# Fused cluster attention, expert layer and final feed-forward layer on one core: values read from the loaded tile, and low parts of the final weights in another order

## The chip, the cores and the metric

The program runs on one core of one Trainium2 chip. The metric is the device time of one execution in microseconds, taken as the median of several runs. Beside it there is one profiled execution, from which all rows below come.

## What is computed

Attention over 2 x 8 heads of 768 tokens with 64 elements, in which a query sees only keys of its own cluster; then a layer of 8 experts of which each token takes the best 2; then a final feed-forward layer with a maximum of three products.

```
mask = q_assign[:, :, :, None] == k_assign[:, :, None, :]      # nearest of 16 centroids
scores = np.where(mask, scale * np.matmul(q, k.transpose(0, 1, 3, 2)), -1000000000.0)
attn = np.exp(scores - scores.max(-1)) ; attn /= attn.sum(-1) + 1e-09
x = np.matmul(attn, v)                       # (2, 8, 768, 64) -> (1536, 512)
...
for e in range(8):                           # moe_w1: 512 x 1024, moe_w2: 1024 x 512
    h = np.maximum(x[mask] @ w1[e], 0.0)     # tokens that have e among their two
    out[mask] += top2_w[mask, k, None] * (h @ w2[e])
...
h = np.maximum(np.maximum(x @ w1, x @ w2), x @ w3)             # 512 x 768 each
return h @ w_out                                               # 768 x 512
```

## The kernel before

Every engine has its own program, written out by hand with semaphores; there is no scheduler. A product of two float32 matrices is made of three products of high and low parts: ACT rounds the high part (`..._hi`), DVE subtracts it from the original and so gets the low part (`..._lo`), and PE multiplies (`split_matmul`, L827 to L829).

**Attention.** The 16 heads are taken in 8 pairs; head `2u` uses the buffers with `h = 0`, head `2u+1` those with `h = 1`. A pair has 12 slots, each one block of 128 queries: PE makes scores two slots ahead (L743, L745), DVE takes the row maximum (L1308), ACT the exponential (L1025), PE transposes the probabilities (L774), ACT and DVE copy half of them each (L1054, L1328), and after slots 3, 7 and 9 of a pair and slot 1 of the next one PE multiplies half a head's probabilities by the values (`half_outputs`, L791, counted by `s_pv`). Between these, each next head is prepared: DVE marks the clusters (L1274 to L1284) and makes `q_low` and `k_low` (L1251, L1257), GpSimd doubles the high parts (`double_high`, L590, L594), copies the values from `vals` to `v_rows` (`copy_v`, L582) by adding a tile of zeros, and adds the gate logits (`add_logits`, L606). SP's queue loads q, k and v of later heads (`next_pair`): the next values of a buffer as soon as GpSimd has copied the last ones (`s_vsp`).

**Routing**, then **19 expert tiles** of 256 or 128 rows. The last tile has 128 rows (`small` with `after = 0`). In it PE multiplies the first layer, waits for ACT's copy of the rows, turns them back (`turn_h`, L882), turns two blocks of marks (L907) and runs the second layer. Meanwhile the weights of the final layer are split: parts `(i, half)` with i = 0, 1, 2 for its three first matrices and 3 for `ffn_out` (`ffn_high`, L1103 on ACT; `ffn_low`, L1475 on DVE). `combine_first` (L1556 to L1563, DVE) adds up the gathered expert rows of the first 256 tokens, PE turns them (L933), ACT takes the high part (L1176), DVE the low part (`combined_low`, L1578).

**Final layer**, 6 groups of 256 tokens. PE's first group waits for both parts of the rows, for `s_fmx` (the counter of DVE's maxima, which is raised by 2 at the start since both buffers are free) and, matrix by matrix, for the weights' parts:

```
                    pe.wait_ge(s_fc1, GC * g + gc + 1)
                    pe.wait_ge(s_fmx, GC * g + gc + 1)
                    for i in range(3):
                        ...
                        if gc == 0:
                            pe.wait_ge(s_fh, 2 * i + 2)
                            pe.wait_ge(s_fl, 2 * i + 2)
```

## Time and profile before

| | before |
|---|---|
| median of 3 runs (lowest, highest) | 942.58 us (942.33, 942.74) |
| the profiled execution's own time | 938.38 us |
| its span, first to last instruction | 936.6 us |
| busy share PE, DVE, ACT, GpSimd | 93%, 63%, 52%, 17% |
| mean granted clock of PE | 0.976 |

The attention takes the first 305 us of the span, the routing up to about 335, the expert tiles up to 709, and the final layer the rest from 721. A mean granted clock of 1 would be 2.4 GHz all the time. The profiled execution's own time is 4.2 us below the median of the runs shown.

### The profile page before, as it was taken

Reading aid. Unit: us, or ns where it says so; the run is one execution under the profiler, and the core shown is the slowest. Engines: PE = TensorE matmul, PEld = TensorE weight load, DVE = VectorE, ACT = ScalarE, POOL = GpSimd, SP = SyncE. Lnnn points to the kernel's source line nnn. Section 1 sums busy time; section 2 is a strip of 40 time slices with the busy share of each in tenths; the row PEclk is TensorE's granted clock in tenths of the full one; section 3 lists DMA queues with packets and bytes.
Section 4 is the critical chain, followed back from the end, with each engine's and each line's share of the span. In section 5 each row is a group of like instructions: output and inputs, shape, how many; then the busy total and the mean of one; then the engine's idle time right before and its main releaser. Section 6 shows DMA issues by size and latency. Waiting matters only on the chain.

```text
span 936.6 us, 17302 instructions
## 1 busy us (share of the span) xinstructions
PE 872.7 (93%) x5783; PEld 755.0 (81%) x5783; DVE 594.5 (63%) x929; ACT 485.6 (52%) x842; POOL 157.0 (17%) x162
## 2 busy tenths in 40 slices
PE   4999999999999169999999999999996999999998
PEld 3768777777776158998989989898884999999997
DVE  4887887887886848767667576676758323323321
ACT  3777777777776327647556475564645111111111
POOL 2322332232230012011020110201103011011000
PEclk9999999999999569999999999999997999999999
DMA  5112112112100469978779687796775022022000
GB/s 117 27 43 52 42 38 54 42 27 66 42 1 17 136 211 307 319 225 292 245 230 306 224 262 265 234 296 216 249 295 157 13 67 62 5 68 67 1 23 23
DMA packets 119662, 125.62 MB, mean 134 GB/s; under 512 B 45521, under 2 KB 90705, under 8 KB 119633
## 3 DMA queue, kind: packets, MB, share of 16 engines
q1 hardware_dynamic: 112944, 102.69, 35.2%
q0 software_dynamic: 6688, 22.55, 7.4%
q8 instruction: 17, 0.28, 0.1%
q14 instruction: 13, 0.10, 0.0%
HBM read 110.80 MB, written 14.42 MB: 134 GB/s over the span
## 4 chain that ended last, share of the span: by engine, by line
PE 83%; DVE 10%; issue 4%; DMA 1%; ACT 1%; DVEq 0%; SPq 0%; POOL 0%; ACTq 0%; POOLq 0%
PE ps L827 20%; PE ps L829 19%; PE ps L828 19%; PE ps L791 6%; PE ps L774 5%; PE ps L743 3%; PE ps L745 3%; PE ps L719 2%; PE ps L820 2%; PE ps L708 2%; DVE probsT L1328 1%; PE ps L705 1%; DVE negmax L1308 1%; DVE crank L1274 1%; DVE ffn_w_lo L1475 1%
## 5 line engine op out<-in xcount | busy, mean ns | idle before, releaser
L1456 DVE TENSOR_TENSOR w_lo<-raw,w_hi 128x1024 fp32r<-128x1024 f32 x152 | 182.7, 1223 | 72.1 <-ACT w_hi L1086 71.4
L1086 ACT CAST w_hi<-raw 128x1024 fp32r<-128x1024 f32 x152 | 156.3, 1051 | 49.8 <-PE ps L829 49.7
L827 PE MATMUL ps<-xT_hi,ffn_w_hi 128*128 128x256 f32 x432 | 123.0, 285 | 3.5 <-DVEq L1587 3.5
L828 PE MATMUL ps<-xT_lo,ffn_w_hi 128*128 128x256 f32 x432 | 122.9, 285 | 0.0
L829 PE MATMUL ps<-xT_hi,ffn_w_lo 128*128 128x256 f32 x432 | 122.9, 284 | 0.0
L1308 DVE TENSOR_REDUCE negmax<-ps 128x1 f32<-128x768 f32 x96 | 91.6, 954 | 35.0 <-PE ps L745 30.1
L827 PE MATMUL ps<-xT_hi,w_hi 128*128 128x256 f32 x384 | 109.6, 285 | 2.5 <-DVE xT_lo L1464 1.9
L828 PE MATMUL ps<-xT_lo,w_hi 128*128 128x256 f32 x384 | 109.4, 285 | 0.0
L829 PE MATMUL ps<-xT_hi,w_lo 128*128 128x256 f32 x384 | 109.3, 285 | 0.0
L827 PE MATMUL ps<-w_hi,hT_hi 128*128 128x512 f32 x248 | 98.2, 396 | 0.0
L1025 ACT ACTIVATE probs<-ps,negmax 128x768 f32<-128x768 f32 x96 | 86.7, 903 | 21.8 <-DVE negmax L1308 18.0
L829 PE MATMUL ps<-w_hi,hT_lo 128*128 128x512 f32 x248 | 96.7, 390 | 0.0
L828 PE MATMUL ps<-w_lo,hT_hi 128*128 128x512 f32 x248 | 96.6, 389 | 0.0
L1187 ACT COPY h_one<-ps 128x256 f32<-128x256 f32 x36 | 13.4, 373 | 156.3 <-PE ps L829 156.3
L774 PE MATMUL ps<-cst,probs 128*128 128x128 f32 x576 | 82.7, 277 | 4.9 <-DVE probsT L1328 4.8
L827 PEld LDWEIGHTS ps<-xT_hi,ffn_w_hi 128*128 128x128 f32 x432 | 83.7, 194 | 4.1 <-issue 3.9
L828 PEld LDWEIGHTS ps<-xT_lo,ffn_w_hi 128*128 128x128 f32 x432 | 83.6, 194 | 0.2
L829 PEld LDWEIGHTS ps<-xT_hi,ffn_w_lo 128*128 128x128 f32 x432 | 83.6, 194 | 0.0
L827 PEld LDWEIGHTS ps<-xT_hi,w_hi 128*128 128x128 f32 x384 | 74.5, 194 | 3.5 <-issue 3.0
L743 PE MATMUL ps<-k_top,q_top 80*128 80x384 f32 x192 | 74.4, 388 | 2.1 <-ACT k_top L1007 1.5
L774 PEld LDWEIGHTS ps<-cst,probs 128*128 128x128 f32 x576 | 65.6, 144 | 11.4 <-DVE probsT L1328 7.3
L828 PEld LDWEIGHTS ps<-xT_lo,w_hi 128*128 128x128 f32 x384 | 74.5, 194 | 0.4
(196 smaller groups left out, 1670.3 us busy)
## 6 DMA issues: line engine op xcount, KB each, us to landing
raw<-in_moe_w SPq DMA_DIRECT2D x152, 512.0 KB, 4.6
expert_out<-y_sb POOLq DMA_DIRECT2D x12, 512.0 KB, 3.6
f_raw<-in_ffn_w SPq DMA_DIRECT2D x3, 1536.0 KB, 13.9
qk<-in_q SPq DMA_DIRECT2D x16, 192.0 KB, 2.8
qk<-in_k SPq DMA_DIRECT2D x16, 192.0 KB, 3.2
vals<-in_v SPq DMA_DIRECT2D x16, 192.0 KB, 3.3
x<-x_pair SPq DMA_DIRECT2D x8, 384.0 KB, 3.1
out<-y_sb SPq DMA_DIRECT2D x6, 512.0 KB, 2.8
```

The lines of the kernel that those rows point to most:

```text
L708: mm = pe.matmul(bank[:, t * 2 * C:(t + 1) * 2 * C], qkT[h][:, t * P:(t + 1) * P], centT[:, bass.ds(head, 1), :].rearrange("p a c -> p (a ...
L743: pe.matmul(score_bank(i)[:, half, :], q_top[h][:, t * P:(t + 1) * P], k_top[h][:, at], start=True, stop=False)
L745: mm = pe.matmul(score_bank(i)[:, half, :], q_hl[h][:, t * P:(t + 1) * P], k_lh[h][:, at], start=False, stop=True)
L774: mm = pe.transpose(pt_bank[:, bank, kt * P:(kt + 1) * P], probs[:, i % 2, (bank * HT + kt) * P:(bank * HT + kt + 1) * P], ident)
L791: mm = pe.matmul(pv_bank[half * D:(half + 1) * D, 0:HALF], v_rows[g // 2][:, kt, :], probsT[:, g % 2, kt, :], start=(kt < 2), stop=(kt >= ...
L827: pe.matmul(dst, a_hi, b_hi, start=first, stop=False)
L828: pe.matmul(dst, a_hi, b_lo, start=False, stop=False)
L829: return pe.matmul(dst, a_lo, b_hi, start=False, stop=last)
L1025: act.activation(probs[:, i % 2, :].rearrange("p (a n) -> p a n", a=2), score_bank(i), ACT.Exp, bias=negmax[:, i % 2:i % 2 + 1], accum_out ...
L1086: act.copy(w_part(0, c), raw[:, c, :]).then_inc(s_split_a, 1)
L1308: dve.reduce_max(negmax[:, i % 2:i % 2 + 1], score_bank(i), AX.XY, negate=True).then_inc(s_negmax, 1)
L1456: dve.tensor_tensor(w_part(1, c), raw[:, c, :], w_part(0, c).bitcast(F32), ALU.subtract).then_inc(s_split_d, 1)
```

## The change

1. GpSimd's copy of the values is dropped, with its tiles and its semaphore. PE's value matmuls read the loaded tile `vals` and wait for its load. SP loads the next values of a buffer only when PE's value matmuls have read it for the last time.
2. In the last expert tile, PE turns the two blocks of marks before the second half of the rows, not after it.
3. Of the eight halves of the final layer's weights, the fourth, `(1, 1)`, is moved: on ACT from ahead of the last expert rows' copy to behind it, on DVE from ahead of `combine_first` to behind it, ahead of `combined_low(0)`.
4. DVE raises `s_fmx` and `s_fyd` at the start of the expert stage, not behind all low parts.

```
-        v_rows = [sb(f"v_rows{h}", [P, QT, D], at=attn) for h in range(2)]
...
+            def second_values(u):
+                sp.wait_ge(s_pv, 4 * u + 2)
+                load_v(1, 2 * u + 1)
+
             def next_pair(u):
...
                 load_qk(0, 2 * u + 2)
-                sp.wait_ge(s_vsp, 2 * u + 1)
-                load_v(0, 2 * u + 2)
+                if not first:
+                    second_values(u)
...
                 load_qk(1, 2 * u + 3)
                 if not first:
                     store_x(u - 1)
-                sp.wait_ge(s_vsp, 2 * u + 2)
-                load_v(1, 2 * u + 3)
+                sp.wait_ge(s_pv, 4 * u + 4)
+                load_v(0, 2 * u + 2)
...
+            second_values(PAIRS - 1)
             store_x(PAIRS - 2)
...
                 double_high(1, 2 * u + 1)
-                copy_v(1, 2 * u + 1, u)
                 if not isinstance(u, int) or u:
                     add_logits(1, u - 1)
                 if not last:
                     double_high(0, 2 * u + 2)
-                    copy_v(0, 2 * u + 2, u + 1)
                 add_logits(0, u)
...
-                pe.wait_ge(s_vsp, 2 * u + g // 2 + 1)
+                pe.wait_ge(s_v[g // 2], 16 * (u + 1))
...
-                    mm = pe.matmul(pv_bank[half * D:(half + 1) * D, 0:HALF], v_rows[g // 2][:, kt, :],
+                    mm = pe.matmul(pv_bank[half * D:(half + 1) * D, 0:HALF], vals[g // 2][:, kt, :],
...
                 turn_next(after, loaded)
-                turn_h(i, h, 1)
                 if not after:
                     pe.wait_ge(s_lhot, 2)
                     for t in range(2):
                         mm = pe.transpose(xp_bank(0)[:, t * P:(t + 1) * P], last_hot[:, t, :], ident)
                     mm.then_inc(s_lsp, 1)
+                turn_h(i, h, 1)
...
                     act.wait_ge(s_split_d, 8 * TILES + 8)
-                    for i in (0, 1):
-                        ffn_high(i, 0)
-                        ffn_high(i, 1)
+                    ffn_high(0, 0)
+                    ffn_high(0, 1)
+                    ffn_high(1, 0)
...
+            ffn_high(1, 1)
             ffn_high(2, 0)
...
             dve.sem_inc(s_yd, 1)
+            dve.sem_inc(s_fmx, 2)
+            dve.sem_inc(s_fyd, 1)
...
                 if last:
-                    for i in (0, 1):
-                        ffn_low(i, 0)
-                        ffn_low(i, 1)
+                    ffn_low(0, 0)
+                    ffn_low(0, 1)
+                    ffn_low(1, 0)
...
             combine_first()
+            ffn_low(1, 1)
             combined_low(0)
             for i in (2, 3):
                 ffn_low(i, 0)
                 ffn_low(i, 1)
-            dve.sem_inc(s_fmx, 2)
-            dve.sem_inc(s_fyd, 1)
```

How the instructions stand on DVE between the last expert tile and the first group of the final layer, before the change (the low parts are L1475, `combine_first` L1556 to L1563, `combined_low` L1578):

```order
L1475 TENSOR_TENSOR ffn_w_lo<-f_raw,ffn_w_hi 128x1536 x4
L1556 TENSOR_SCALAR y<-y,first_gate 128x512
L1559 SCALAR_TENSOR_TENSOR y<-y,first_gate 128x512
L1556 TENSOR_SCALAR y<-y,first_gate 128x512
L1559 SCALAR_TENSOR_TENSOR y<-y,first_gate 128x512
L1563 SCALAR_TENSOR_TENSOR y<-ps,last_gate,y 128x512 x2
L1578 TENSOR_TENSOR xT_lo<-ps,xT_hi 128x512 x2
L1475 TENSOR_TENSOR ffn_w_lo<-f_raw,ffn_w_hi 128x1536 x2
L1475 TENSOR_TENSOR ffn_out_lo<-f_raw,ffn_out_hi 128x1536 x2
```

The same place of the changed kernel, where these lines have the numbers L1470, L1551 to L1558 and L1573:

```order
L1470 TENSOR_TENSOR ffn_w_lo<-f_raw,ffn_w_hi 128x1536 x3
L1551 TENSOR_SCALAR y<-y,first_gate 128x512
L1554 SCALAR_TENSOR_TENSOR y<-y,first_gate 128x512
L1551 TENSOR_SCALAR y<-y,first_gate 128x512
L1554 SCALAR_TENSOR_TENSOR y<-y,first_gate 128x512
L1558 SCALAR_TENSOR_TENSOR y<-ps,last_gate,y 128x512 x2
L1470 TENSOR_TENSOR ffn_w_lo<-f_raw,ffn_w_hi 128x1536
L1573 TENSOR_TENSOR xT_lo<-ps,xT_hi 128x512 x2
L1470 TENSOR_TENSOR ffn_w_lo<-f_raw,ffn_w_hi 128x1536 x2
L1470 TENSOR_TENSOR ffn_out_lo<-f_raw,ffn_out_hi 128x1536 x2
```

One of the four low parts ahead of the combined rows now stands behind them, and ahead of the two low parts of the turned rows.

SP's queue in the loop over the middle pairs, before (in the waits, `misc_bank_full` is `s_mfull` and `v_rows_ready` is `s_vsp`):

```order
L475 ISA [waits misc_bank_full]
L475 DMA qk<-in_q 128x6x64
L475 DMA qk<-in_k 128x6x64
L507 REGISTER_ALU
L479 DMA vals<-in_v 128x6x64 [waits v_rows_ready]
L509 REGISTER_ALU
...
L499 DMA x<-x_pair 128x6x128
L479 DMA vals<-in_v 128x6x64 [waits v_rows_ready]
```

And in the changed kernel (`outT_in_psum` is `s_pv`):

```order
L473 ISA [waits misc_bank_full]
L473 DMA qk<-in_q 128x6x64
L473 DMA qk<-in_k 128x6x64
L501 ISA
L477 ISA [waits outT_in_psum]
L477 DMA vals<-in_v 128x6x64
...
L497 DMA x<-x_pair 128x6x128
L516 REGISTER_ALU
L477 DMA vals<-in_v 128x6x64 [waits outT_in_psum]
```

The two loads of values keep their places in the queue. What they wait for is now PE's last reading of the buffer, and the first of them fills buffer 1 for the running pair, the second buffer 0 for the next one.

## Rows read from the trace of the kernel before

**Rows 1.** The page: busy us, share of the span and instructions of each engine.
```profile
PE 872.7 (93%) x5783; PEld 755.0 (81%) x5783; DVE 594.5 (63%) x929; ACT 485.6 (52%) x842; POOL 157.0 (17%) x162
```

**Rows 2.** Waits of PE, 40 to 300 us: total, times, longest.
```profile
PE ps L774 <- DVE probsT L1328: 4.4, 8, 0.7
```

**Rows 3.** Timeline of PE, two of the slots that waited: start, duration, [idle before].
```profile
103.20 0.55 PE L774 MATMUL ps<-cst,probs 128*128 128x128 f32 x3 [0.46 <-DVE probsT L1328]
281.05 0.55 PE L774 MATMUL ps<-cst,probs 128*128 128x128 f32 x3 [0.68 <-DVE probsT L1328]
```

**Rows 4.** Timeline of DVE and GpSimd in a head without such a wait and two with.
```profile
82.33 0.95 DVE L1251 SCALAR_TENSOR_TENSOR q_hl<-qkT,q_top 64x768 fp32r<-64x768 f32 x1
82.34 1.82 POOL L582 TENSOR_TENSOR v_rows<-vals,zeros 128x384 f32<-128x384 f32 x1 [0.26 <-POOL k_top L594]
99.88 1.00 POOL L582 TENSOR_TENSOR v_rows<-vals,zeros 128x384 f32<-128x384 f32 x1 [0.27 <-POOL k_top L594]
100.37 1.32 DVE L1251 SCALAR_TENSOR_TENSOR q_hl<-qkT,q_top 64x768 fp32r<-64x768 f32 x1
109.47 0.29 POOL L606 TENSOR_TENSOR gl<-gl,gl_head 128x48 f32 x1 [7.63 <-DVE gl_head L1299]
277.79 1.75 DVE L1251 SCALAR_TENSOR_TENSOR q_hl<-qkT,q_top 64x768 fp32r<-64x768 f32 x1
```

**Rows 5.** One line, DVE's L1283: shortest, median, longest; its first; PE behind it.
```profile
L1283 DVE TENSOR_TENSOR qk<-crank,cbest x16: 257/1019/1329, 14.4 to 274.3; 128x96 f32<-128x96 f32 x16
...
14.37 0.55 DVE L1283 TENSOR_TENSOR qk<-crank,cbest 128x96 f32<-128x96 f32 x1
...
15.14 1.50 PE L727 MATMUL ps<-cst,qk 128*80 128x128 f32 x6 [2.79 <-DVE qk L1284]
```

**Rows 6.** One tile, vals: time to landing; PE's value matmuls of one buffer.
```profile
DMA to landing us min/median/max: 3.1/3.3/6.9
...
61.32 2.16 PE L791 MATMUL ps<-probsT,v_rows 128*64 128x384 f32 x12
...
85.27 2.16 PE L791 MATMUL ps<-probsT,v_rows 128*64 128x384 f32 x12
```

**Rows 7.** Timeline from the last expert tile to the final layer: DVE, ACT, PE.
```profile
702.29 0.66 PE L882 MATMUL ps<-cst,h_rows 128*128 128x128 f32 x4 [0.69 <-ACT h_rows L1133]
705.26 6.77 DVE L1475 TENSOR_TENSOR ffn_w_lo<-f_raw,ffn_w_hi 128x1536 fp32r<-128x1536 f32 x4 [0.96 <-ACT ffn_w_hi L1103]
711.94 0.48 DVE L1556 TENSOR_SCALAR y<-y,first_gate 128x512 f32<-128x512 f32 x1
714.55 1.41 DVE L1563 SCALAR_TENSOR_TENSOR y<-ps,last_gate,y 128x512 f32<-128x512 f32 x2
716.02 1.97 PE L933 MATMUL ps<-cst,y 128*128 128x128 f32 x8 [4.09 <-DVE y L1563]
717.79 0.69 DVE L1578 TENSOR_TENSOR xT_lo<-ps,xT_hi 128x512 fp32r<-128x512 f32 x1 [1.83 <-ACT xT_hi L1176]
718.64 0.69 DVE L1578 TENSOR_TENSOR xT_lo<-ps,xT_hi 128x512 fp32r<-128x512 f32 x1 [0.16 <-ACT xT_hi L1176]
718.51 2.85 ACT L1103 CAST ffn_out_hi<-f_raw 128x1536 fp32r<-128x1536 f32 x2
721.52 0.55 PE L827 MATMUL ps<-xT_hi,ffn_w_hi 128*128 128x256 f32 x1 [3.53 <-DVEq L1587]
```

**Rows 8.** GpSimd's last gather for `combine_first`; DMA issues: us to landing.
```profile
704.83 0.95 POOL L645 DMA_INDIRECT y<-expert_out,safe_at  x1 [0.30 <-issue]
...
y<-expert_out,safe_at POOLq DMA_INDIRECT x4, 3.6
```

**Rows 9.** Window: length, busy us (count) of PE, PEld, DVE, ACT, POOL; granted clock, DMA.
```profile
721.50:725.00 3.50, 3.48 (x17) 3.50 (x18) 3.50 (x3) 0.00 (x0) 2.89 (x3) 0.52 0.46 124
```

**Rows 10.** Timeline of PE where the granted clock rises.
```profile
724.85 0.28 PE L827 MATMUL ps<-xT_hi,ffn_w_hi 128*128 128x256 f32 x1
724.97 0.28 PE L828 MATMUL ps<-xT_lo,ffn_w_hi 128*128 128x256 f32 x1
```

More of the change, by code:

```diff
@@ L270, in cluster_attention_moe_ffn @@
         s_low = sem("qkT_low_parts_ready")
-        s_vsp = sem("v_rows_ready")
         s_fold = sem("fold_ready")
@@ L575, in _ @@
                                zeros[:, 0:1].unsqueeze(2).to_broadcast([P, H, D]), ALU.add).then_inc(s_fold, 1)
-            def copy_v(h, head, count):
-                pool.wait_ge(s_v[h], 16 * (count + 1))
-                if not isinstance(count, int) or count:
-                    pool.wait_ge(s_pv, 4 * count - 2 + 2 * h + 2)
-                pool.tensor_tensor(v_rows[h][:], vals[h][:],
-                                   zeros[:, 0:QT * D].rearrange("p (t d) -> p t d", t=QT), ALU.add).then_inc(s_vsp, 1)
-                pool.wait_ge(s_vsp, head + 1)
             def double_high(h, head):
@@ L609, in _ @@
             double_high(0, 0)
-            copy_v(0, 0, 0)
             def pair(u, last):
                 double_high(1, 2 * u + 1)
-                copy_v(1, 2 * u + 1, u)
                 if not isinstance(u, int) or u:
```

## The prediction

> **What bounds the kernel now.** I read the page first: PE is busy for 93% of the span, DVE for 63%, GpSimd for 17% [rows 1]. An edit can therefore only pay where PE stands still. The waits of PE say where that is. In the attention's steady part there is one kind: the second half of the probabilities' transposes waits for DVE's copy of the slot before, 8 times, 4.4 us in all [rows 2]. The timeline has them once a pair, all in odd heads: five in a row of 0.46 like the one at 103.20, 35.6 us apart, and three longer ones, as the last of 0.68 us [rows 3]. Between the expert tiles and the final layer PE waits for the combined rows (4.09 us) and then for the counter of the maxima (3.53 us) [rows 7]. These two places are what the change touches.
>
> **Why the attention waits.** DVE's `q_low` of an even head takes 0.95 us, and GpSimd's copy that starts 10 ns later takes 1.82 instead of 1.00; in the odd head the copy starts at 99.88, `q_low` at 100.37 takes 1.32, and ends at 101.69, 0.81 after the copy's end [rows 4]. So the one that comes second stands still until the other is done. `q_low` loses 1.32 - 0.95 = 0.37 us in each of five odd heads, and 0.80 in the last (1.75). DVE's row maximum and copy follow it in its queue, and PE waits for that copy. The Trainium skill (SBUF - State Buffer, "Who interferes with whom") has it that a DVE instruction with two SBUF inputs contends with a GpSimd instruction that reads SBUF, and that the one that issues second blocks fully. The trace agrees: 1.32 and 1.82 us in place of 0.95 and 1.00. By the rule the gate-logit adds take the same lock, which is a rival below.
>
> **Part 1: the copies go.** Of the eight waits, what is got back is the smaller of the wait and of what `q_low` lost. That is the whole wait for the three long ones (`q_low` lost 0.80 in the last, where PE waited 0.68), and 0.37 of 0.46 for the five others, so that 5 x 0.09 = 0.45 of the 4.4 stays [rows 2, 3]: 3.95 us. At the start the first copy also stands in the way of the first marks: L1283 takes 0.55 us at 14.37 where 0.257 is its shortest, and PE, which waited 2.79 for the marks there, can start 0.29 sooner [rows 5]. Together 4.2 us. Nothing is taken off PE itself. The bounds: nothing, if another GpSimd instruction fills the place; and 4.4 + 0.3 = 4.7, if all waits go.
>
> The values now arrive later. Buffer 1 is free when the value matmuls end at 61.32 + 2.16 = 63.48, and its next use starts at 85.27: 21.8 us, against a load that lands in 3.3 us, 6.9 at the longest [rows 6]. Buffer 0's interval is as long, by the same pattern (slot 7 to slot 3 of the next pair). SP's queue holds the loads of q and k behind the new waits. Those wait themselves for PE's later slots (slot 3 behind slot 1, slot 10 behind slot 7), so nothing behind is held up. I cost it at nothing; the cover is 18 us per load.
>
> **Part 2: the marks first.** PE stands idle for 0.69 us until ACT's copy of the rows is there, and two transposes of the size of the four that take 0.66 fit [rows 7]. The second layer starts a tenth or two earlier. What it leads to is ACT's copy and the matmuls behind it; but the next to need them is DVE at 714.55, long after. The end of that chain is set by DVE, so: nothing.
>
> **Part 3: one low part behind the combined rows.** DVE runs four low parts from 705.26, then starts `combine_first` at 711.94: (711.94 - 705.26) / 4 = 1.67 us each. With three it starts at 710.27. The gathered rows must be there: the last is issued from 704.83 to 705.78 and they land in 3.6 us [rows 8], so by 709.4. `combine_first` keeps its length and ends at 714.55 + 1.41 - 1.67 = 714.29. PE's turns start at 714.35 (before 716.02). ACT's first high part was taken so that DVE could start at 717.79, 1.77 after PE's start: now at 716.12. In between DVE stood idle for 1.83 us; the moved low part takes 1.67 and ends at about 715.96. It fits with 0.16 to spare; without that cover it would cost up to 1.67. The second low part of the rows ends at 718.64 + 0.69 - 1.67 = 717.66. ACT's moved part is done by then many microseconds ago, as it has been free of work for over 4 us there.
>
> **Part 4: the counter early.** Before, PE had all it needed at 719.33 and was let go at 721.52, when ACT's last high part (718.51 + 2.85 = 721.36) let DVE's queue come to the counter. Now it starts right behind the rows' low part, 717.66 + 0.09 = 717.75. What is late next: the third matrix's low parts. DVE makes them until 717.66 + 2 x 1.67 = 721.0. PE comes to them after 24 matmuls. At the low clock these start 0.22 us apart (15 starts from 721.52 to 724.85), so at 723.0: no wait. At the full clock they are 0.12 apart [rows 10], so at 720.6, and PE would wait 0.4. Parts 3 and 4 together: 721.52 - 717.75 = 3.8 us.
>
> **The clock there.** The granted clock is 0.52 from 721.5 to 725 [rows 9], the lower of its two levels (1.2 of 2.4 GHz), after the idle stretches before, and it rises at about 724.8. The 15 starts at the low level cost 3.33 - 15 x 0.12 = 1.5 us. With PE at work 3.8 us earlier I take the low stretch to move along, which adds nothing. The bounds: if the clock rises only at the same time as before, the low stretch is 7.1 us, some 32 starts, and loses 7.1 - 32 x 0.12 = 3.3, which is 1.8 more. If the clock never falls, PE gains the 1.5 and 0.3 in the turns' wake, and waits 0.4: 1.4 better.
>
> **Sum.** 4.2 + 3.8 = 8.0 us. Against its own time the profiled execution would go from 938.38 to 930.4. The median of the runs shown is 4.2 us above that execution; the chain is the same program, so I take the 8.0 off 942.58 and predict **934.6 us**.
>
> **The rivals.**
> - *The adds take the copies' place.* With the copy gone GpSimd's add of the gate logits follows `double_high` at once. In odd heads it would start where the copy did, at 99.88, and take 0.29, so it would be over 0.2 us before `q_low` at 100.37. In even heads it would start at 82.34, 10 ns behind `q_low`: a tie [rows 4]. If the adds win in all heads, 5 x 0.29 is not got back in the odd ones and 6 x 0.29 is lost in the even ones: 8.0 - 1.5 - 1.7 = 4.8, 937.8 us. For it: the tie. Against: even heads show no wait at PE, so that a late `q_low` may be hidden.
> - *The clock stays low for longer*: 8.0 - 1.8 = 6.2, 936.4 us. For it: PE's breaks before the final layer become shorter, not longer, but none goes. *It doesn't fall*: 9.4, 933.2 us.
> - *The change doesn't do what it says*: the waits of the attention reappear at the next slot of the pair (nothing of the 4.2), and at the end the moved low part isn't covered (1.7 less), with the clock's later rise (1.8 less). Then 8.0 - 4.2 - 1.7 - 1.8 = 0.3 is left: 942.3 us, no change. It takes three mishaps.
> - *Slower: the values come too late.* A load must land in 21.8 us. There are 14 late loads; if each took 22.5 us, PE would wait 14 x 0.7 = 9.8 us, more than the 8.0 and the bound of a measurement together. At 23.5 us it is 14 x 1.7 = 24 us and the time is 942.6 - 8.0 + 24 = 959. It decides from a landing of 22.4 us on. Against: none took over 6.9.
>
> **How the numbers follow.** A difference of 0.2% (1.9 us) is about what a measurement of this kernel can tell from none. Chances: the sum as it stands 0.60; the adds 0.14; the clock low for longer 0.08; never low 0.06; no change 0.07; slower 0.05. The first four are faster by over 0.2%: 0.88. The range reaches from 932.4 (the sum with all waits gone and the clock's gain: 942.6 - 4.7 - 3.8 - 1.4 = 932.7, rounded out) to 938.4 (the adds' 937.8, with half a microsecond of the clock).
>
> **What the profile would show.** Right: PE's wait for DVE's copy in L774 falls from 4.4 us to under 1; `q_low` has 0.95 in the odd heads from the third pair on; no wait of PE for a load of values; three low parts, then `combine_first`, in the last tile; DVE's idle time of 1.83 before the rows' low part down to under 0.3; PE's first matmul of the final layer within 0.2 us of the second low part, and no wait with L1587's counter. Wrong: waits of L774 in even heads, or adds that overlap `q_low`; a wait of PE for the third matrix's low part; low matmuls (0.21 apart) for more than 3.5 us after the final layer starts. The prediction as a whole falls if the end gives under 2 us or the attention under 1.

## The result, and the profile after

| | before | changed |
|---|---|---|
| median of 5 runs (lowest, highest) | 942.33 us (940.20, 942.74) | 933.24 us (930.70, 934.45) |
| ratio of changed to before (95% interval) | | 0.990 (0.988 to 0.992) |
| the profiled execution's own time, its span | 938.38, 936.6 us | 931.05, 929.1 us |

The change gains 9.1 us in the medians, 7.3 in the two profiled executions. It was timed again beside three experiments below: 0.991 (0.989 to 0.993). Beside the experiments two executions had a much lower granted clock, one of the kernel before (1454 us, clock 0.65) and one of experiment 4 (1048 us, clock 0.79), and the ratios leave both out. The page of the changed kernel, busy us by engine, against [rows 1]: PE's work is the same, and GpSimd has lost its 16 copies, 19.4 us.

```profile
PE 872.7 (94%) x5783; PEld 755.2 (81%) x5783; DVE 589.9 (63%) x929; ACT 485.7 (52%) x842; POOL 137.6 (15%) x146
```

**The attention.** The waits of PE from 40 to 300 us: the row of [rows 2], eight waits for DVE's copy of the probabilities, 4.4 us, is gone. The only one listed is of the last turn, and the kernel before has that one too, at 303.81.

```profile
PE ps L711 <- ACT outT L1025: 0.7, 1, 0.7
```

The five waits of 0.46 us are shorter, though, and not gone: about 0.09 us of each is left, too short for the view to list. The starts tell it. These are the six transposes of one odd head, before and changed; before, the second three started at 103.20 [rows 3].

```profile
102.19 0.55 PE L774 MATMUL ps<-cst,probs 128*128 128x128 f32 x3
```
```profile
100.20 1.19 PE L766 MATMUL ps<-cst,probs 128*128 128x128 f32 x6
```

Before, the second three started 1.01 us behind the first. In the changed kernel all six take 1.19, of which the last three need 0.55, so these start 0.64 behind the first: 0.37 us are gained. From the starts of the same transposes in both traces, the five places with a wait of 0.46 give 0.36 to 0.38 us each, 1.83 together, and the three long ones 0.74, 0.80 and 0.73.

The timeline of DVE and GpSimd in three heads, of which the first two answer to the heads at 82.33 and 100.37 in [rows 4] (`q_low` is L1244 now, the gate-logit add L601):

```profile
80.34 0.95 DVE L1244 SCALAR_TENSOR_TENSOR q_hl<-qkT,q_top 64x768 fp32r<-64x768 f32 x1
80.49 0.95 POOL L601 TENSOR_TENSOR gl<-gl,gl_head 128x48 f32 x1 [0.40 <-POOL k_top L589]
98.03 0.29 POOL L601 TENSOR_TENSOR gl<-gl,gl_head 128x48 f32 x1 [0.41 <-POOL k_top L589]
98.38 0.95 DVE L1244 SCALAR_TENSOR_TENSOR q_hl<-qkT,q_top 64x768 fp32r<-64x768 f32 x1
...
273.91 0.29 POOL L601 TENSOR_TENSOR gl<-gl,gl_head 128x48 f32<-128x48 f32 x1
273.99 1.02 DVE L1244 SCALAR_TENSOR_TENSOR q_hl<-qkT,q_top 64x768 fp32r<-64x768 f32 x1
```

In the even head the add comes 0.15 us after `q_low`, and it is the add that stands still (0.95 for 0.29), which nobody waits for. In the odd head it ends at 98.32, 0.06 before `q_low` starts. `q_low` has 0.95 in both. In two heads only does an add still run when `q_low` starts: at 45.92, where 0.14 us of it are left and `q_low` loses nothing, and in the last head, where 0.21 are left and it costs `q_low` 0.07 (1.02). At the start the marks are no longer held up, and PE waits 2.50 for them, not 2.79 [rows 5]:

```profile
14.20 0.26 DVE L1276 TENSOR_TENSOR qk<-crank,cbest 128x96 f32<-128x96 f32 x1
...
14.68 1.50 PE L719 MATMUL ps<-cst,qk 128*80 128x128 f32 x6 [2.50 <-DVE qk L1277]
```

**From the last tile to the final layer**, PE, DVE and ACT, against [rows 7]:

```profile
698.38 0.66 PE L874 MATMUL ps<-cst,h_rows 128*128 128x128 f32 x4 [0.47 <-ACT h_rows L1125]
...
701.34 5.09 DVE L1470 TENSOR_TENSOR ffn_w_lo<-f_raw,ffn_w_hi 128x1536 fp32r<-128x1536 f32 x3 [0.96 <-ACT ffn_w_hi L1095]
706.36 0.48 DVE L1551 TENSOR_SCALAR y<-y,first_gate 128x512 f32<-128x512 f32 x1
...
708.97 1.41 DVE L1558 SCALAR_TENSOR_TENSOR y<-ps,last_gate,y 128x512 f32<-128x512 f32 x2
710.29 1.75 DVE L1470 TENSOR_TENSOR ffn_w_lo<-f_raw,ffn_w_hi 128x1536 fp32r<-128x1536 f32 x1
...
710.43 1.60 PE L925 MATMUL ps<-cst,y 128*128 128x128 f32 x8 [3.20 <-DVE y L1558]
711.96 1.42 DVE L1573 TENSOR_TENSOR xT_lo<-ps,xT_hi 128x512 fp32r<-128x512 f32 x2
...
712.92 2.85 ACT L1095 CAST ffn_out_hi<-f_raw 128x1536 fp32r<-128x1536 f32 x2 [0.26 <-DMA f_raw<-in_ffn_out]
713.84 0.55 PE L819 MATMUL ps<-xT_hi,ffn_w_hi 128*128 128x256 f32 x1 [1.80 <-DVE xT_lo L1573]
```

DVE makes three low parts and then combines. The moved one (710.29) lies where DVE used to stand idle for 1.83 us, and the rows' low parts follow with no idle time. PE is let go by them and no longer by the counter. ACT's high part of `ffn_out` runs beside PE's matmuls and no longer ahead of them.

The end of the low clock, where [rows 10] had 724.85 and 724.97:

```profile
717.60 0.33 PE L821 MATMUL ps<-xT_hi,ffn_w_lo 128*128 128x256 f32 x1
717.76 0.28 PE L819 MATMUL ps<-xT_hi,ffn_w_hi 128*128 128x256 f32 x1
```

**Where the time went**, from five milestones on PE of the two profiled executions: last turn of the attention (its start), first expert matmul, `turn_h`'s second half in the last tile, first matmul of the final layer, end of the span.

| stretch | before | changed | difference |
|---|---|---|---|
| start to the attention's last turn | 303.81 | 299.28 | -4.53 |
| to the first expert matmul | 35.00 | 35.28 | +0.28 |
| to `turn_h`'s second half | 363.48 | 363.82 | +0.34 |
| to the first matmul of the final layer | 19.23 | 15.46 | -3.77 |
| to the end | 215.08 | 215.26 | +0.18 |
| span | 936.6 | 929.1 | -7.5 |

### The profile page after: what moved, and what is told of

The parts are those of the page before. It is cut to its first block, busy times and chain, and to the rows that moved or that the text cites. A ratio compares the mean times of both kernels' runs of the same rounds, so it can differ in the third digit from the quotient of the medians.

```text
span 929.1 us, 17264 instructions
## 1 busy us (share of the span) xinstructions
PE 872.7 (94%) x5783; PEld 755.2 (81%) x5783; DVE 589.9 (63%) x929; ACT 485.7 (52%) x842; POOL 137.6 (15%) x146
## 4 chain that ended last, share of the span: by engine, by line
PE 85%; DVE 8%; issue 4%; DMA 1%; ACT 1%; DVEq 0%; SPq 0%; POOL 0%; ACTq 0%; POOLq 0%
PE ps L819 20%; PE ps L821 19%; PE ps L820 19%; PE ps L783 6%; PE ps L766 6%; PE ps L735 3%; PE ps L737 3%; PE ps L711 2%; PE ps L700 2%; PE ps L812 2%; PE ps L697 1%; DVE crank L1267 1%; DVE probsT L1321 1%; PE ps L874 1%; PE ps L719 1%
## 5 line engine op out<-in xcount | busy, mean ns | idle before, releaser
L821 PEld LDWEIGHTS ps<-xT_hi,w_lo 128*128 128x128 f32 x384 | 74.5, 194 | 0.0
```

What stands on the lines that cost most here:

```text
L821: return pe.matmul(dst, a_lo, b_hi, start=False, stop=last)
```

## The experiments

The profiles of the experiments give the same five stretches, and these are far steadier than medians. From `turn_h` to the end ("the tail" below) the kernels that leave the end as it was have 234.31 (before), 234.12 and 234.13 us; those with the changed end have 230.72, 230.73, 230.72 and 230.76. The tail tells 0.1 us apart.

One thing has to be known for the first stretch. PE's matmuls of scores stand at the low clock at first, 0.32 us apart. In some executions, of any version, they reach the full clock near 22 us, in others near 31 (29.9 to 32.3), and the latter have the attention's end 2.5 to 3.2 us later. With the copies it is at 303.81 and 304.01 against 306.52 to 306.99. The two kinds have to be compared each with its own, and single executions are told below as "early" or "late" in this sense.

**1. Part 1 alone.** Kernel before, with

```
-                pe.wait_ge(s_vsp, 2 * u + g // 2 + 1)
+                pe.wait_ge(s_v[g // 2], 16 * (u + 1))
...
-                    mm = pe.matmul(..., v_rows[g // 2][:, kt, :], ...
+                    mm = pe.matmul(..., vals[g // 2][:, kt, :], ...
```

and GpSimd's copies and SP's waits as in the change.

> Part 1 alone: values read from the loaded tile, GpSimd's copies dropped; the rest as before. Theory (the copies held up q_low on DVE, and PE waited for it): the waits of PE for DVE's copy between 40 and 300 us go from 4.4 us to 0 to 0.5, the last turn of the attention (303.81 before) comes at about 299.3, and the time falls by about 4.2 us; the final layer keeps its 19.2 us from the second turn of the rows (702.29) to its first matmul (721.52). Rival (what was gained is of the end, and the attention's gain is lost in the routing and at the clock's rise behind it): the time falls by under 2 us.

Measured: 937.42 us, ratio 0.9959 (0.9945 to 0.9972). The attention of this late execution ends at 302.44, against 306.52 to 306.99 of the three late ones with copies: 4.1 to 4.5 us. The tail is 234.13, unchanged. So the attention's gain is this part's, and the end owes nothing to it.

**2. The low part alone.** Kernel before, with ACT's and DVE's `(1, 1)` moved:

```
                     ffn_low(0, 1)
                     ffn_low(1, 0)
-                    ffn_low(1, 1)
...
             combine_first()
+            ffn_low(1, 1)
             combined_low(0)
```

> Part 3 alone: the fourth half of the weights moved behind the combined rows on both engines, the counter raised where it was. Theory (two waits in a row, each with its own price): combine_first starts 1.67 us sooner; the release by the counter comes when ACT's last high part is done, also up to 1.67 sooner, less if the load of that matrix isn't there; from the second turn of the rows to the first matmul of the final layer 17.6 to 17.9 us in place of 19.2. The time falls by 1.3 to 1.7 us. Rival (the counter alone decides, and it hangs on the last weight matrix's load): 19.2 us stay and the time doesn't change.

**3. The counter alone.** Kernel before, with the two signals raised ahead of the expert loop:

```
             dve.sem_inc(s_yd, 1)
+            dve.sem_inc(s_fmx, 2)
+            dve.sem_inc(s_fyd, 1)
...
                 ffn_low(i, 1)
-            dve.sem_inc(s_fmx, 2)
-            dve.sem_inc(s_fyd, 1)
```

> Part 4 alone: the counter of the maxima raised at the start, the low parts in their old order. Theory: PE starts right behind the rows' second low part, 0.1 us behind it in place of 2.2; from the second turn of the rows to the first matmul 17.1 us in place of 19.2; the time falls by about 2.1 us, give or take 1 for the clock. Rival (PE only waits for something else, as the low parts of the third matrix): less than 1 us.

**4. Both of them**, without parts 1 and 2.

> Parts 3 and 4 together, attention and marks as before. Theory: the two add up, 15.5 us from the second turn of the rows to the first matmul of the final layer, as in the changed kernel; the time falls by 3.8 us. The 4.4 us of PE's waits in the attention stay. Rival (the end's gain needs the marks' new place or the attention's shift): not 15.5 but 16 us or more.

Measured for the three, with PE's first matmul of the final layer below (kernels 2, 3, 4). The kernel before had a median of 941.53 us beside them. The ratios are not the quotients of these medians (for the counter that would be 0.9985), and the difference is as large as what is sought, so the tail decides here:

| | median us | ratio (interval) | `turn_h` to first matmul | tail |
|---|---|---|---|---|
| before | | | 19.23 | 234.31 |
| low part | 940.43 | 0.9993 (0.9979 to 1.0006) | 17.33 | 232.29 |
| counter | 940.16 | 0.9998 (0.9986 to 1.0011) | 17.49 | 233.17 |
| both | 938.38 | 0.9966 (0.9952 to 0.9981) | 15.32 | 230.77 |

```profile
723.44 0.55 PE L827 MATMUL ps<-xT_hi,ffn_w_hi 128*128 128x256 f32 x1 [4.18 <-DVEq L1589]
```
```profile
720.32 0.55 PE L827 MATMUL ps<-xT_hi,ffn_w_hi 128*128 128x256 f32 x1 [1.80 <-DVE xT_lo L1580]
```
```profile
720.95 0.55 PE L827 MATMUL ps<-xT_hi,ffn_w_hi 128*128 128x256 f32 x1 [1.95 <-DVE xT_lo L1581]
```

The low part alone brings the rows earlier, but PE then waits 4.18 us for the counter, where it waited 3.53: the counter hangs on all low parts, and those on ACT's high part of `ffn_out`, whose weights have by now just been loaded (ACT waits 0.49 us for that DMA). The counter alone frees PE as soon as the rows are there, and the rows are no earlier. The forecasts for `turn_h` to the first matmul were 17.6 to 17.9, 17.1 and 15.5 us: the low part did a little better (its transposes ran at the full clock, 1.09 us), the counter 0.4 worse (PE started 0.46 and not 0.1 us behind the rows' low parts). In the tail the two give 2.0 and 1.1 us alone and 3.5 together: not quite a sum, since each alone runs into what the other removes. Of the 1.74 us by which the counter alone brings the first matmul forward, 0.6 is lost again to the clock: it rises 22.4 us after `turn_h`, as before (22.5), so that the low stretch behind the first matmul is 4.9 us and not 3.3. Neither alone is told from no change by its ratio; together they are. The low part's ratio (-0.7 us) is smaller than its tail (-2.0), and its interval reaches to -2.0; in its profiled execution the experts took 364.37 us, 0.5 to 1.3 more than in the profiles of the other parts. There the clock rises 6.0 us after the first expert matmul and 28 matmuls are low; where 14 are (experiments 1, 5, 6 and 7) the experts take 363.0 to 363.3 us, and 14 x 0.09 = 1.3 us is the difference.

**5. The marks alone.** Kernel before, with `turn_h(i, h, 1)` moved behind the marks' transposes.

> Part 2 alone: the marks are turned ahead of the second half of the rows. Theory: PE's wait of 0.69 us for the rows becomes about 0.45, the second layer starts 0.1 to 0.2 us sooner, DVE's chain is as before, and from the second turn of the rows to the first matmul of the final layer it stays 19.2 us: no change of the time. Rival (the second layer's end leads): the time falls by 0.2 us or more at the first matmul.

Measured: 942.05 us, ratio 1.0009 (0.9994 to 1.0023); `turn_h` to first matmul 19.23, tail 234.12. PE waits 0.47 and not 0.69 for the copied rows, and nobody gains by it.

**6. A GpSimd instruction of the same kind in the copies' place.** Changed kernel; GpSimd adds two tiles of zeros into a spare tile where it copied the values:

```
+            def fill_spare(h, head):
+                pool.tensor_tensor(spare[h][:], zeros[...], zeros[...], ALU.add).then_inc(s_spare, 1)
+                pool.wait_ge(s_spare, head + 1)
```

> The changed kernel with an addition of two tiles of zeros into a spare tile on GpSimd where the copies were, of the same size, which nobody reads. Its result is the same. Theory (what cost time was GpSimd's reading at the moment of q_low, not the values' way): q_low takes 1.3 us or more again in odd heads, PE's waits for DVE's copy between 40 and 300 us come back to about 4 us, and the time rises by 4 us over the changed kernel. Rival (the values' shorter way gave the gain: PE and SP no longer wait on GpSimd): no waits, and the time of the changed kernel.

Measured: 938.81 us, ratio 0.9979 (0.9968 to 0.9990). An early execution, whose attention ends at 304.06, against 303.81 before and 299.28 changed. Nothing of the attention's gain is left; the end's is (tail 230.72). The waits of PE, and one even and one odd head:

```profile
PE ps L776 <- DVE probsT L1331: 3.6, 9, 0.5
```
```profile
81.25 0.82 POOL L584 TENSOR_TENSOR spare<-zeros 128x384 f32<-128x384 f32 x1
...
99.30 0.83 POOL L584 TENSOR_TENSOR spare<-zeros 128x384 f32<-128x384 f32 x1
...
81.42 1.47 DVE L1254 SCALAR_TENSOR_TENSOR q_hl<-qkT,q_top 64x768 fp32r<-64x768 f32 x1
99.98 0.96 DVE L1254 SCALAR_TENSOR_TENSOR q_hl<-qkT,q_top 64x768 fp32r<-64x768 f32 x1
```

Here the add is 0.17 us ahead of `q_low` in the even head and nearly done in the odd one, so the even heads are the ones that wait, and not the odd ones as I had expected. That answers a question of the rival: a delay in the even heads is not hidden from PE. An instruction of this length that comes 0.17 us ahead there costs `q_low` 0.52 us and PE 0.37.

How much is lost goes by the overlap. `q_low` starts 0.66 us before this add ends and loses 0.52; with the copies it started 0.51 before the end and lost 0.37, and in the last head, where the copy ran from 277.72 to 278.73, 0.94 and lost 0.80 [rows 4]. Each time that is 0.14 us less than the overlap, and the odd head here, with an overlap of 0.15, loses 0.01.

**7. A GpSimd instruction of like length that reads next to nothing.** As 6, but with a memset of 128x768 and an add of one column:

```
+                pool.tensor_tensor(spare[:, 2 * QT * D:], zeros[:, 0:1], zeros[:, 0:1], ALU.add)
+                pool.memset(spare[:, 0:2 * QT * D], 0.0).then_inc(s_spare, 1)
```

> The changed kernel with a memset of a spare tile of 128x768 on GpSimd where the copies were (and an addition of one column ahead of it), which nobody reads. From the first rows of the trace, where a memset of 128x480 takes about 0.5 us, it should take some 0.8 us, nearly what a copy took. Theory (it is the reading that collides with DVE's second input): q_low keeps 0.95 us in all heads in which it overlaps the memset, PE doesn't wait for DVE's copy, and the time is that of the changed kernel within 0.5 us. Rival (whatever GpSimd does at that moment holds up DVE): q_low takes 1.2 us or more and 3 to 4 us are lost, as with the additions.

Measured: 933.55 us, ratio 0.9923 (0.9902 to 0.9944). PE has no wait of this kind between 40 and 300 us. The late attention ends at 302.20, as 302.44 and 302.45 without it.

```profile
83.29 0.74 POOL L585 MEMSET spare<- 128x768 f32 x1
...
100.86 0.74 POOL L585 MEMSET spare<- 128x768 f32 x1
...
83.34 0.95 DVE L1254 SCALAR_TENSOR_TENSOR q_hl<-qkT,q_top 64x768 fp32r<-64x768 f32 x1
101.37 0.95 DVE L1254 SCALAR_TENSOR_TENSOR q_hl<-qkT,q_top 64x768 fp32r<-64x768 f32 x1
```

The memset starts 0.05 us ahead of `q_low` and runs beside it for 0.69 us; both keep their lengths. With the add of zeros an overlap of 0.66 cost 0.52. So it is not GpSimd's being busy that stops `q_low`; what the two instructions differ in is that the memset reads no tile. The Trainium skill (SBUF - State Buffer, "Who interferes with whom") has it that a DVE instruction with two SBUF inputs contends with a GpSimd instruction that reads SBUF, not with one that only writes it. The runs agree: 1.47 against 0.95 us.

**8. A second low part behind the rows.** Changed kernel, DVE alone:

```
                     ffn_low(0, 1)
-                    ffn_low(1, 0)
...
             combine_first()
-            ffn_low(1, 1)
+            ffn_low(1, 0)
             combined_low(0)
+            ffn_low(1, 1)
```

> The changed kernel with one more low part moved: only (0, 0) and (0, 1) ahead of combine_first, (1, 0) behind it and (1, 1) behind the rows' low parts. Theory (DVE's queue ahead of the combined rows is the chain): combine_first starts up to 1.67 us sooner, unless the gathered rows or the last rows' product (ready 6.9 us after the second turn of the rows in the changed kernel's trace) hold it up, so that the first matmul of the final layer comes 1.0 to 1.6 us sooner; the second matrix's low part is ready 1.7 us behind the rows, ahead of PE's 2.6 to 5 us; the third's 5.0 us behind, so PE waits 0 to 0.5 for it at the low clock. In all 1.0 to 1.5 us below the changed kernel. Rival (the gathered rows land too late): combine_first waits, and nothing is gained.

Measured: 932.35 us, ratio 0.9902 (0.9883 to 0.9922), which the medians can't tell from the changed kernel's 0.990. The profile can: PE, then ACT.

```profile
711.51 1.09 PE L925 MATMUL ps<-cst,y 128*128 128x128 f32 x8 [1.54 <-DVE y L1557]
714.77 0.55 PE L819 MATMUL ps<-xT_hi,ffn_w_hi 128*128 128x256 f32 x1 [2.17 <-DVE xT_lo L1572]
...
720.24 0.33 PE L820 MATMUL ps<-xT_lo,ffn_w_hi 128*128 128x256 f32 x1
...
715.66 2.85 ACT L1095 CAST ffn_out_hi<-f_raw 128x1536 fp32r<-128x1536 f32 x2 [2.38 <-DMA f_raw<-in_ffn_out]
```

The first matmul comes 1.81 us sooner after `turn_h` (13.65 for 15.46). But the clock then stays low until 720.24, 5.5 us where the changed kernel has 3.8 (8 more matmuls, 0.7 us), so that the tail gains only 1.04 (229.68). The clock rises 19.2 us after `turn_h`, as in the changed kernel (19.3), although PE starts 1.8 us sooner. PE has no wait for the third matrix's low parts.

**9. The changed kernel again**, on the chip of the three that follow.

> The changed kernel once more, beside the three below on the same chip. If the time of a run depends on when PE's clock rises for the first time (near 22 us in some profiles, near 31 us in others, with the end of the attention 2.6 to 2.9 us later in the latter), the runs fall into two groups some 2.7 us apart, near 930.9 and 933.6 us, and the kernel before does the same 8 us higher (near 938.5 and 941.5). If the spread is something else, they lie evenly between. The median should be 931 to 934 us either way, and the ratio to the kernel before 0.990 to 0.993.

Measured: 933.86 us (930.79, 933.36, 933.86, 934.24, 934.70), before 938.46 once and 940.52 to 943.02 eight times; ratio 0.991 (0.9887 to 0.9933). On another chip 23 runs of before gave 7 from 938.23 to 938.83, none up to 941.18, and 16 from there to 942.91: two groups. A third chip had 5 of 34 up to 938.86 and the other 29 from 940.11 to 942.86, the gap being narrower there. Its profiled execution is a late one, attention's end at 302.45, tail 230.73. Its scores before and at the rise of the clock:

```profile
22.66 0.67 PE L735 MATMUL ps<-k_top,q_top 80*128 80x384 f32 x1
...
28.45 0.52 PE L735 MATMUL ps<-k_top,q_top 80*128 80x384 f32 x1
...
31.01 0.35 PE L735 MATMUL ps<-k_top,q_top 80*128 80x384 f32 x1
```

The early execution of the same program has at that place:

```profile
22.11 0.42 PE L735 MATMUL ps<-k_top,q_top 80*128 80x384 f32 x1
22.55 0.34 PE L735 MATMUL ps<-k_top,q_top 80*128 80x384 f32 x1
```

The column of the granted clock has no entry ahead of its first change and shows full speed there; the lengths of the matmuls are what tells it.

**10. PE kept busy before the final layer.** Changed kernel, with matmuls of constants that nobody reads (5 ahead of the combined rows' transposes, 3 behind them):

```
+            def stay_busy(count):
+                for _ in range(count):
+                    pe.matmul(ps[:, 5, :], ident, cst[:, 0:512], start=True, stop=True)
...
+            stay_busy(5)
...
             turn_combined(0)
+            stay_busy(3)
```

> The changed kernel with matmuls whose results nobody reads in PE's two idle stretches at the end: 5 of 128x512 behind the last rows' combination (3.20 us idle), 3 behind the transposes of the combined rows (1.80 us idle). Theory: the idle stretches are what lets the clock fall; with them filled the clock stays at its upper level, the transposes take 1.09 us and not 1.60, and the first 18 matmuls of the final layer start 0.12 apart and not 0.21, which gives 18 x 0.09 = 1.6 and 0.5, together up to 2.1 us less than the changed kernel. Rival: the clock falls all the same or is low already when the fillers start (they then take 0.85 us each, which is 4.3 us in 3.2 us of idle time, and hold up the transposes): 1 to 2 us more than the changed kernel.

Measured: 933.01 us (932.88 to 933.44), ratio 0.9909 (0.9887 to 0.9932). PE:

```profile
709.74 4.46 PE L812 MATMUL ps<-cst 128*128 128x512 f32 x10
714.03 1.04 PE L932 MATMUL ps<-cst,y 128*128 128x128 f32 x8
714.90 2.74 PE L812 MATMUL ps<-cst 128*128 128x512 f32 x6
717.08 0.68 PE L824 MATMUL ps<-xT_hi,ffn_w_hi 128*128 128x256 f32 x1
717.60 0.28 PE L825 MATMUL ps<-xT_lo,ffn_w_hi 128*128 128x256 f32 x1
```

The clock does not fall: transposes in 1.04, matmuls 0.12 apart from the second on. But I had sized the fillers wrongly: each is two records of 0.43 at the full clock, 4.3 us for five where the idle time is 3.2. The transposes start 1.0 us after their rows are there, and the first matmul 0.43 later after `turn_h` than in experiment 9 (16.04 for 15.61). Still the tail is 0.87 shorter (229.86 for 230.73). Both halves of the expectation came true: the theory's gain and the rival's delay.

**11. The same with two low parts behind, and at the start of the experts.** Kernel 8, with `stay_busy(2)` and `(3)` at the end, `(8)` ahead of the first expert rows' transposes and `(2)` behind them.

> The kernel with two low parts behind the combined rows, with matmuls that nobody reads in the idle stretches: 2 and 3 at the end (1.54 and 2.17 us idle), 8 at the start of the wait of 7.6 us for the first expert rows, 2 behind their transposes (1.9 us idle). Theory: at the start of the experts the clock is low until 4.3 us after the first matmul (20 matmuls started 0.21 apart for 0.12: 1.8 us lost, and 0.9 us in the transposes, 1.97 for 1.09 us); work ahead of it moves the rise forward and gets back up to 2.7 us; at the end another 26 x 0.09 = 2.3 us. Together up to 5 us less than the 932.35 us of that kernel without fillers, so 927.5 to 930. Rival: the chip does not count this work, or the rise comes after a longer stretch than the fillers cover: 932 us, or up to 2 us above it where a filler stands in the way.

Measured: 930.87 us (927.05 to 931.87), ratio 0.9876 (0.9852 to 0.9900). PE at the first expert rows and in the final layer:

```profile
326.15 9.74 PE L812 MATMUL ps<-cst 128*128 128x512 f32 x16
335.73 1.04 PE L817 MATMUL ps<-cst,x_in 128*128 128x128 f32 x8
...
338.82 0.36 PE L824 MATMUL ps<-xT_hi,w_hi 128*128 128x256 f32 x1 [0.33 <-issue]
...
719.03 0.35 PE L824 MATMUL ps<-xT_hi,ffn_w_hi 128*128 128x256 f32 x1 [1.42 <-DVE ffn_w_lo L1480]
```

The fillers run at the low clock until it rises near 331.5, about 10 us sooner than in the other profiles, and are again too long: the first expert matmul is 1.1 us later than in experiment 9 (338.82 for 337.74). The expert stage is then 1.8 us shorter (361.84 for 363.63), a net gain of 0.7. In the final layer the clock stays up, and now what was late next shows: PE waits 1.42 us for the third matrix's low parts. The tail is 229.04, 1.7 under the changed kernel. This is the fastest version measured, though it stays above the 927.5 to 930 that I had forecast; its interval still touches that of experiment 9 on the same chip.

**12. PE kept busy at the very start.** Changed kernel, 2 fillers ahead of the first marks, 1 ahead of the first scores.

> The changed kernel with 2 matmuls of 128x512 that nobody reads in PE's idle time of 2.50 us before the marks of the first head are turned, and one in the 1.51 us before its first scores. Theory: PE's idle time at the very start decides whether the clock rises for the first time near 22 us or only near 31 us; with it filled all runs rise early, so that the slower group (2.6 to 2.9 us above) is gone: median near 930.9 us, and the runs within 1 us of one another. Rival: the moment of the rise does not depend on this work: the same two groups and the same median as the changed kernel, near 933.

Measured: 932.81 us (931.47 to 933.34), ratio 0.9902 (0.9879 to 0.9924). PE:

```profile
18.98 0.34 PE L744 MATMUL ps<-k_lh,q_hl 128*128 128x384 f32 x1
...
22.12 0.55 PE L697 MATMUL ps<-cst,qk 128*128 128x128 f32 x3 [1.41 <-ACT qkT L1004]
...
27.36 0.52 PE L742 MATMUL ps<-k_top,q_top 80*128 80x384 f32 x1
...
31.91 0.34 PE L742 MATMUL ps<-k_top,q_top 80*128 80x384 f32 x1
```

Neither forecast held. The clock is up already for the first scores, but behind a wait of 1.41 us it falls again and is low from about 24 to 31 us. The attention ends at 301.37, between early (299.28) and late (302.45). So work ahead of it does move the first rise. What decides between 22 and 31 us in executions of one program is not shown: the starts of PE's instructions up to 22 us, which differ by 0.3 us between the two executions of the changed kernel and by 0.7 over all profiles but this one, don't separate the two.

## Why the prediction was right, and where it was not

I forecast 934.6 us, and 933.2 was measured, within the range. The nearness has luck in it: the median gained 9.1 us where I had 8.0, and the two profiled executions 7.3, and the measured 933.2 is also what I had given for a clock that doesn't fall, which it does (0.50 from 710.9 to 717.7 us). Step by step:

*The attention: 4.2 us.* Measured 4.53 in the profiles. Of that 0.17 is there before the kernels differ (PE's matmul at 9.61 started at 9.44), 0.29 are the marks at the start as forecast, and 4.07 the waits, for which I had 3.95. The five short waits gave 1.83 for my 1.85, and 5 x 0.09 stayed as forecast. The term that was a little short is that of the three long ones: 2.27 for 2.1. Experiments 1, 6 and 7 show the cause: it comes with part 1 alone, goes with an instruction that reads in the same place, and stays with one that doesn't.

*The adds as a rival.* It fell: the tie in the even heads went to `q_low`. Adds that overlap `q_low`, which I had named as a sign against me, are there in six even heads, but there it is the add that stands still. In the odd heads I had "over 0.2 us before `q_low`"; it was 0.06. Against the rival I had also said that even heads might be hidden. Experiment 6 shows that a delay of 0.52 us isn't, though 0.15 of it is. But the rival's price was wrong too. An add that ends before `q_low` starts costs nothing, so the 5 x 0.29 for the odd heads had no ground, and in the even heads the loss is what overlaps less 0.14 us, at most 0.15 for an add of 0.29 and not 0.29. The one add that held `q_low` up, in the last head, cost 0.07. Had all even heads lost the tie, `q_low` would have lost about 1 us in all (an estimate: 7 x 0.15), and PE less, and not the 3.2 of the rival; no run shows this.

*Values and marks: nothing.* No wait of PE for a load of values, and experiments 1 and 5 agree.

*The end: 3.77 us.* To the first matmul it was 3.77 (19.23 to 15.46), but by luck: two errors cancel. The rows' low parts ended 17.04 us after `turn_h` and now 15.00, so 2.04 sooner, not 1.67: the transposes took 1.60 and not 1.97, as the clock was still up when they began. And PE started 0.46 us after the second low part, where I had put 0.09 with no row of such a start behind it. The 0.46 stands alike in experiment 3 (719.17 + 0.69 to 720.32). My sign "within 0.2 us" missed. This term, mis-sized by 0.37, is the steady part of the miss. The 2.04 is not steady: in experiments 6 and 7, which have the same end, the clock falls as the transposes start, they take 1.97, the rows' low parts end at 15.37, which is my 1.67 sooner, and PE starts at 15.82; but then only 14 matmuls are low, and the tail is the same. So between executions the first matmul and the low stretch behind it shift against each other, and it is the tail, 3.5 to 3.6 us shorter in all of them, that is to be compared. That both parts are needed, experiments 2 to 4 show: 2.0 and 1.1 alone, 3.5 together.

*The clock: nothing.* This step missed. The low stretch behind the first matmul is 3.8 us (713.84 to 717.60), 17 matmuls where there were 15; 2 x 0.09 = 0.18 us is given back, which is the table's last difference. I had named more than 3.5 as the sign against me. It is a small piece of the rival "low for longer", which had 1.8. I had assumed that the low stretch moves along with PE's start, and it does not. By the granted clock it is from 714.6 to 724.8 before and from 710.9 to 717.7 in the changed kernel; measured from `turn_h`, it ends at 22.5 and 19.3, 3.2 us sooner, while PE starts 3.8 sooner. With the counter alone PE starts 1.7 us sooner and the clock rises where it did before, at 22.4; with a second low part behind the rows (experiment 8) PE starts 1.8 us sooner than in the changed kernel, and the clock rises at 19.2. So the low stretch behind the first matmul is 3.0 to 3.3 us in the kernels before, 1, 2 and 5, 4.9 with the counter alone, 3.1 to 4.3 in six profiles with both parts, and 5.6 in experiment 8; it is gone when the idle time is filled (experiments 10 and 11). Why the rise comes sooner with the low part moved is not shown; the idle time ahead of the transposes is 3.20 us there and was 4.09. At the first expert matmul the low stretch was 3.7 and is 4.2 us; in the profiles of experiments 5 and 1 it is 3.2 and 3.0 there, so that such differences come without the change, and the table's +0.28 and +0.34 are not told from them.

*The base.* I took the gain off the median of the runs shown, all of which lie in the late group, while the profiled execution was an early one: that is the larger part of the 4.2 us between them, which I left unexplained. Like with like, the early ones give 938.38 - 931.05 = 7.3 and (by their times alone, as they have no profile) 938.46 - 930.79 = 7.7 us, under my 8.0. In the spans of the first pair, which differ by 7.5, the attention and the end gave 4.53 + 3.59 = 8.1, and 0.6 is lost in the routing and the experts, where nothing was changed but the place of the marks in the last tile; the medians give 9.1 and 8.6, as the groups' shares differ from median to median. Within the late group the runs of the kernel before still spread by 1.7 to 2.8 us, and why is open.

## What to carry to other kernels

- When a short wait recurs in a fixed pattern, look for two instructions of DVE and GpSimd that overlap, and compare each with its undisturbed length; then ask what moves into the place of the one that is removed, to a tenth of a microsecond, and price it by its overlap, not by its length.
- A start that hangs on two conditions gives less for each alone (2.0 and 1.1 us of the tail here, neither told from nothing by the times) than for both (3.5); take the wait that comes last from the profile, then the one behind it, before judging either edit alone.
- Price a shorter stall in front of PE together with its clock, which need not rise sooner because PE starts sooner; count the starts at the low level, and compare stretches between milestones where medians of single runs fall into groups.

## What the runs showed of the hardware

- The first rise of PE's clock comes near 22 or near 31 us in executions of the same program, and costs 2.5 to 3.2 us at the end of the attention.
- With unread matmuls in the idle stretches the clock stayed up at the end (experiment 10), and its rise came forward at the experts, from about 342 to 331.5 us (experiment 11); in experiment 12 it fell again behind a later wait of 1.41 us.
- The clock's rise in the final layer did not follow PE's start: 22.5 and 22.4 us after `turn_h` where PE started at 19.2 and 17.5, and 19.3 and 19.2 where it started at 15.5 and 13.7.
- A memset of 128x768 on GpSimd (0.74 us) runs beside `q_low` with no loss to either; an add of 128x384 (0.83 us) that starts 0.17 us ahead costs it 0.52 us. Over four overlaps from 0.15 to 0.94 us the loss was the overlap less 0.14.
- Between the end of the rows' second low part and PE's first matmul behind a chain of waits lie 0.46 us.
